# Attention, two feed-forward stages, one core: raw queries and keys asked for one pair sooner, weight slabs in the last third, windows of values issued by ScalarE

### What is the reference?

```python
q_d, k_d, v_d = (mean over 4 neighbours of q, k, v)        # 576 -> 144 positions, 64 wide
out_up = np.repeat(sm_attn(q_d, k_d, v_d), 4, axis=2)
mask = np.abs(pos[:, None] - pos[None, :]) < 4
scores = np.where(mask, scale * q @ k.T, -1e9)
out = out_up + softmax(scores) @ v                         # attn_out
x = attn_out as (2304, 512)
h = x @ w_in                                               # 512 -> 2048
x = (h * np.tanh(softplus(h))) @ w_out                     # 2048 -> 512
e_idx = argmax(x @ w_gate + modality_bias[modality_id])
out[mask] = gate_w * (np.maximum(x[mask] @ w1[e], 0) @ w2[e])   # one of 8 experts a token
```

### Which lines change?

The last raw queries and keys are asked for one period earlier, and the order of the first transfers is another. The windows of values are issued by ScalarE, behind the exponential of the local scores. Eight slabs instead of ten are loaded during attention, all from pair 10 on, and the other eight behind it. The high and low parts of x get memory of their own and are made in pairs 6 to 9, one quarter a pair, and not in pair 14.

```diff
-        NWA = 10
+        NWA = 8
@@ memory: xh and xl stand ahead of attention's tiles @@
-        LOAD_SLAB = (2, 4, 6, 8, 12, 12, 13, 13, 14, 14)
+        LOAD_SLAB = (10, 11, 12, 12, 13, 14, 14, 15)
+        SPLIT_SLAB = (11, 12, 13, 14)
 
         def slabs_hi(p):
-            return [j for j in range(IN_ATT) if LOAD_SLAB[j] + 1 == p]
+            return [j for j in range(IN_ATT) if SPLIT_SLAB[j] == p]
 
         def slabs_lo(p):
-            return [j for j in range(IN_ATT) if LOAD_SLAB[j] + 2 == p]
-
-        SPLIT_X = 14
+            return [j for j in range(IN_ATT) if SPLIT_SLAB[j] + 1 == p]
+
+        SPLIT_X = 6
@@ SyncE @@
             load_raw(0, 0)
             load_raw(0, 1)
             load_raw(1, 0)
+            load_raw(1, 1)
             load_pooled(0)
-            load_windows(0)
-            load_raw(1, 1)
+            load_pooled(1)
+            load_raw(2, 0)
             for p in range(NPAIR):
-                if p:
-                    load_windows(p)
-                if p // 2 + 2 < NQUAD:
-                    load_raw(p // 2 + 2, p % 2)
-                if p + 1 < NPAIR:
+                if 0 < p < NPAIR - 1:
                     load_pooled(p + 1)
+                g, is_k = p // 2 + 2 + p % 2, 1 - p % 2
+                if g < NQUAD:
+                    load_raw(g, is_k)
@@ GpSimd @@
-                        if p == SPLIT_X + 1:
-                            pool.wait_ge(x_lo, NK)
+                        wait(pool, x_lo, min(p - SPLIT_X, NK))
...
-                if p == SPLIT_X:
-                    x_part_lo(0)
+                if SPLIT_X <= p < SPLIT_X + NK:
+                    x_lo_of(0, p - SPLIT_X)
@@ ScalarE @@
+            def load_windows(p):
+                wait(act, pv, 3 * p - 3)
+                for h in range(2):
+                    act.dma_start(vwin[:, p % 2, 1:LT - 1, h, :], window_rows(p, h, True)).then_inc(vwin_in[p % 2], 16)
+                    act.dma_start(vwin[:, p % 2, 0:LT:LT - 1, h, :], window_rows(p, h, False)
+                                  ).then_inc(vwin_in[p % 2], 16)
...
                 exp_local(p)
+                if p:
+                    load_windows(p)
                 if t:
                     turned_copy(*t[1], TURN_BANK)
...
+            load_windows(0)
...
             for p in range(NPAIR):
-                if p == SPLIT_X:
+                if SPLIT_X <= p < SPLIT_X + NK:
                     act.wait_ge(x_out, 3 * (H // 2))
-                    act.wait_ge(turned, 6 * NQUAD)
-                    act.wait_ge(pool_scored, SPLIT_X)
-                    x_part_hi(0)
+                    x_hi_of(0, p - SPLIT_X)
                 period(p)
```

More of the change, by code:

```diff
@@ L119, in build @@
         WA = alloc(early, "WA", [P, NWA * SLAB], F32R)
+        xh = alloc(early, "xh", [P, NK, TB], F32R)
+        xl = alloc(early, "xl", [P, NK, TB], F32R)
         att = ExitStack()
@@ L148, in build @@
         WB = alloc(early, "WB", [P, (NF - NWA) * SLAB], F32R)
-        xh = alloc(early, "xh", [P, NK, TB], F32R)
-        xl = alloc(early, "xl", [P, NK, TB], F32R)
         gh = alloc(early, "gh", [P, 2, TB], F32R)
@@ L412, in load_raw @@
                                      rows_of(src, g, s, h)).then_inc(raw_in[is_k][g % 2], 16)
[L414 to L419, removed]
             def load_pooled(p):
@@ L563, in period, with x_lo_of @@
                     split_lo(j)
+            def x_lo_of(i, kk):
+                pool.wait_ge(x_hi, i * NK + (kk + 1))
+                pool.tensor_tensor(xl[:, kk, :], xT[:, ds(i * TB + kk * N, TB)], xh[:, kk, :].bitcast(F32),
+                                   ALU.subtract).then_inc(x_lo, 1)
             def x_part_lo(i):
                 for kk in range(NK):
-                    pool.wait_ge(x_hi, i * NK + (kk + 1))
-                    pool.tensor_tensor(xl[:, kk, :], xT[:, ds(i * TB + kk * N, TB)], xh[:, kk, :].bitcast(F32),
-                                       ALU.subtract).then_inc(x_lo, 1)
+                    x_lo_of(i, kk)
             pool.wait_ge(later_clear, 2)
@@ L722, in _, with x_hi_of @@
                     turned_copy(0, is_k, c, FIRST_TURN[is_k][c])
+            load_windows(0)
+            def x_hi_of(i, kk):
+                act.copy(xh[:, kk, :], xT[:, ds(i * TB + kk * N, TB)]).then_inc(x_hi, 1)
             def x_part_hi(i):
@@ L726, in x_part_hi @@
                 for kk in range(NK):
-                    act.copy(xh[:, kk, :], xT[:, ds(i * TB + kk * N, TB)]).then_inc(x_hi, 1)
+                    x_hi_of(i, kk)
             for p in range(NPAIR):
-                if p == SPLIT_X:
+                if SPLIT_X <= p < SPLIT_X + NK:
                     act.wait_ge(x_out, 3 * (H // 2))
-                    act.wait_ge(turned, 6 * NQUAD)
-                    act.wait_ge(pool_scored, SPLIT_X)
-                    x_part_hi(0)
+                    x_hi_of(0, p - SPLIT_X)
                 period(p)
```

### What does the profiler show before the change?

How to read it: one execution, slowest core, us unless ns; L and a number is a source line. 1 busy time by engine, 2 the same in 40 slices (tenths; PEclk the granted TensorE clock), 3 DMA queues, 4 the chain that set the end, 5 groups by cost and what they waited for, 6 DMA issues and landing times.

```text
span 860.9 us, 15748 instructions
## 1 busy us (share of the span) xinstructions
PE 811.1 (94%) x5245; PEld 705.8 (82%) x5246; DVE 449.1 (52%) x895; ACT 380.9 (44%) x754; POOL 194.6 (23%) x208
## 2 busy tenths in 40 slices
PE   5888988999999999999999999996999999999994
PEld 4777877899899899889989989985778888888883
DVE  6887785798555555565555555687631111111110
ACT  3566655676544544554454454660432222222221
POOL 2656576674100200100020020003111111111110
PEclk9899797999999999999999999997999999999998
DMA  9999999220100000000000003121521111111110
GB/s 144 157 170 157 166 163 201 83 67 1 38 1 0 1 37 0 0 37 0 0 37 0 0 0 108 53 75 37 183 86 49 37 42 44 43 41 37 48 37 15
DMA packets 87663, 51.43 MB, mean 60 GB/s; under 512 B 63936, under 2 KB 76736, under 8 KB 87616
## 3 DMA queue, kind: packets, MB, share of 16 engines
q1 hardware_dynamic: 84496, 40.87, 24.4%
q0 software_dynamic: 3120, 9.96, 3.5%
HBM read 41.38 MB, written 9.70 MB: 59 GB/s over the span
## 4 chain that ended last, share of the span: by engine, by line
PE 79%; SPq 5%; DVE 5%; DMA 3%; issue 3%; ACT 2%; POOL 2%; DVEq 0%; ACTq 0%; POOLq 0%
PE ps L1587 8%; PE ps L1589 8%; PE ps L1588 8%; PE ps L1465 8%; PE ps L1466 8%; PE ps L1467 8%; PE ps L1422 7%; PE ps L1427 7%; PE ps L1421 7%; SPq L411 3%; PE ps L1610 2%; PE ps L1482 1%; DMA kraw<-in_k_dram 1%; PE ps L1577 1%; PE ps L1359 1%
## 5 line engine op out<-in xcount | busy, mean ns | idle before, releaser
L748 ACT ACTIVATE Eb<-ps 128x384 f32<-128x384 f32 x96 | 47.0, 490 | 135.4 <-PE ps L1427 132.7
L1074 DVE TENSOR_SCALAR Tb<-Eb 128x384 f32<-128x384 f32 x96 | 43.0, 448 | 119.8 <-ACT Eb L748 119.8
L568 POOL TENSOR_TENSOR xl<-xT,xh 128x384 fp32r<-128x384 f32 x24 | 26.4, 1131 | 279.8 <-ACT xh L727 279.8
L1422 PE MATMUL ps<-xh,WA 128*128 128x384 f32 x240 | 81.4, 339 | 0.0
L1421 PE MATMUL ps<-xh,WA 128*128 128x384 f32 x240 | 81.1, 338 | 0.0
L1084 DVE TENSOR_TENSOR Eb<-Eb,Rb 128x384 f32<-128x384 f32 x96 | 57.8, 602 | 35.8 <-ACT Rb L755 35.5
L753 ACT ACTIVATE Rb<-Tb 128x384 f32<-128x384 f32 x96 | 50.5, 526 | 53.3 <-DVE Tb L1076 53.3
L1262 DVE TENSOR_TENSOR hTl<-ps,hTh 128x1024 fp32r<-128x1024 f32 x19 | 23.3, 1224 | 96.7 <-ACT hTh L834 96.7
L1465 PE MATMUL ps<-WA,gh 128*128 128x512 f32 x180 | 72.8, 405 | 0.5 <-DVE xT L980 0.5
L1467 PE MATMUL ps<-WA,gl 128*128 128x512 f32 x180 | 71.2, 395 | 0.0
L1466 PE MATMUL ps<-WA,gh 128*128 128x512 f32 x180 | 71.1, 395 | 0.0
(11 more groups left out here) (228 smaller groups left out, 1898.2 us busy)
## 6 DMA issues: line engine op xcount, KB each, us to landing
wsraw<-in_moe_w_dram SPq DMA_DIRECT2D x32, 256.0 KB, 3.6
qraw<-in_q_dram SPq DMA_DIRECT2D x32, 144.0 KB, 5.1
kraw<-in_k_dram SPq DMA_DIRECT2D x32, 144.0 KB, 5.3
vdraw<-in_v_dram SPq DMA_DIRECT2D x16, 288.0 KB
y_rows<-yrow SPq DMA_DIRECT2D x6, 768.0 KB, 3.6
vwin<-in_v_dram SPq DMA_DIRECT2D x32, 122.5 KB
Wraw<-in_moe_w_in_dram SPq DMA_DIRECT2D x10, 256.0 KB, 5.2
Wraw<-in_moe_w_out_dram SPq DMA_DIRECT2D x10, 256.0 KB, 7.4
```

The costliest lines, as they stand in the source:

```text
L1422: pe.matmul(dst, lo, xh[:, kk, :], start=False, stop=False)
```

### How fast was the old version?

| what | value |
| --- | --- |
| time, median of 3 runs | 859.97 us (859.52 to 863.88) |
| profiled execution: time, span | 862.66 us, 860.9 us |
| TensorE busy | 811.1 us (94%) |
| VectorE, ScalarE, GpSimd busy | 449.1, 380.9, 194.6 us |
| TensorE's granted clock, mean | 0.971 |
| DMA | 51.43 MB in 87663 packets, 63936 of them under 512 B |
| PE waits for kraw, qraw, vwin up to 250 us | 6.3 + 1.7, 6.9, 2.7 us |

### What was predicted before the run?

Attention was taken to be ordered by SyncE's never-free queue and full DMA, with added issues lengthening the ScalarE-TensorE loop. +8 us over fourteen pairs, less 2 at the start and 1 for x's split: +5 us, 865 us, range 850 to 877.

### Did it help?

The kernel now needs 0.71% more time.

| | time, us | ratio to before, 95% interval |
| --- | --- | --- |
| before | 860.28 (859.52 to 863.88) | |
| after | 867.73 (865.96 to 870.19) | 1.0071 (1.0050 to 1.0093) |

The change makes the kernel slower by 0.5 to 0.9%. The ratio is not the quotient of the two medians: by it the loss is 6.1 us, by the medians 7.4 us. An execution over 1.5% above the fastest of its kernel counts as slow and is left out of the ratios; of all runs told here only that of 863.93 us has such, two of twelve. The execution that the profile shows took 865.96 us, the shortest of the five after; that of before took 862.66 us.

A forecast was written before the change was run, and what follows sets the result against it.

The forecast's parts named there:

- SyncE's queue is never free, so what leaves it is a relief: Attention stage, SyncE: issues follow without a gap, 7.4 us a pair before any slab; 2.1 us a pair leaves it.
- The issue time sits in the loop between ScalarE and TensorE: Between local exponential and second turned copy: ScalarE is serial there, so added issues lengthen its loop with TensorE.
- 1.5 to 2.0 us of issues make the pairs 8.7 to 9.2 us: Attention pairs: the loop takes about 7.2 us without the wait for keys, 8.7 to 9.2 us with the issues.
- A mean near 7.9 us a pair before, 8.5 after: Fourteen attention pairs: 8.5 us on average against near 7.9, +8 us, allowing for some overlap of issue and exponential.
- The wait for keys goes: TensorE in attention: its wait for raw keys, 1.0 us in the pair read, should go as raw data comes sooner.
- Two slabs go behind the attention, 1 MB, about 6 us of transfers: Attention's DMA: two slabs, 1 MB, move behind the stage, about 6 us of DMA at 165 GB/s.
- 2 us less at the start: Start of attention: the first keys should land some 2 us earlier, taken off the sum.
- 1 us less for the split of x that leaves pair 14: Pair 14 of attention: moving the split of x out of it takes 1 us off the sum.
- The other side: If an issue costs ScalarE almost nothing: pairs of 7.3 us, kernel near 851 us; faster by over 0.5% given 0.35.

### Why was the prediction right, and where its terms were off?

The prediction was slower by 5 us, 865 us; the kernel took 867.73 us against 860.28, slower by 7.4 us. The cause forecast is the one that the runs show; that the sum of the terms came this near is in part luck.

The main cause is the one it named: the four transfers of the windows of values, moved from SyncE's queue to ScalarE's program. With the windows alone moved the kernel took 869.15 us (before, beside it, 861.6), and with all else of the change kept but the windows back on SyncE 861.77 us. The other two parts cancel: raw data sooner alone 864.70 us, late slabs with the early split of x alone 857.60 us (before, beside them, 861.7).

- SyncE's queue is never free, so what leaves it is a relief: the reading was right, the weight wrong. After the change SyncE waits 54.6 us for GpSimd's sums where it waited 2.8 us, and the time did not fall. The queue didn't set the pace alone; what its relief is worth without the cost on ScalarE was not measured.
- The issue time sits in the loop between ScalarE and TensorE: shown, by transfers that carry next to nothing: eight of 512 B a pair on ScalarE gave 869.71 us, four gave 862.25 us, none 861.77 us. TensorE's wait for ScalarE's copies of the probabilities rose from 2.8 to 8.8 us between four and eight.
- 1.5 to 2.0 us of issues make the pairs 8.7 to 9.2 us: the issues took 2.03 us in a typical pair, but the pair then lasted 8.2 us, since what reads ScalarE's program runs about 1 us ahead of the engine (an issue at 92.36 us, the exponential that stands ahead of it at 93.34 us). I allowed for such an overlap in a half sentence and didn't size it. Four tiny transfers, 1.1 us of issues a pair, cost nothing; eight, 2.1 us a pair, cost 7.5 us over fifteen pairs.
- A mean near 7.9 us a pair before, 8.5 after: this is the term that was mis-sized. By the starts of pairs 2 to 15 the mean was 8.53 us before and 8.81 us after. I had spread the stage over one pair too many. The difference was forecast as 0.6 us a pair, +8 us, and was 0.28 us, 3.6 us over thirteen pairs, in two executions that lie 3.3 us apart. The 3 us taken off for the start and for the split of x brought the sum back near the measured time; that is luck.
- The wait for keys goes: it did, 5.0 us from 20 to 150 us. But the time isn't given back: with raw data sooner as the only edit the kernel was slower by 0.1 to 0.6%, and TensorE waited for copies and windows instead.
- Two slabs go behind the attention, 1 MB, about 6 us of transfers: late slabs with the early split of x, alone, gave 0.3% (0.04 to 0.58%), some 2.7 us. With the windows on ScalarE nothing of that is left (869.25 us). The traces fit one reason: with late slabs alone eight pairs in a row ran at 7.3 to 7.5 us, and with ScalarE's issues as well only the last pair was below 7.5.
- 2 us less at the start: the local scores of pair 2 began 0.7 us sooner (31.27 against 31.96 us).
- 1 us less for the split of x that leaves pair 14: no run moved it alone. Pair 14 lasted 9.9 us before and 7.0 after, but TensorE's wait in it before, 2.0 us, was for windows.
- Not foreseen: the transfers of the gate's small tables now land late, VectorE waits 2.9 us for them and TensorE 4.0 us, and TensorE then runs at 1.2 GHz (granted clock 0.50 from 50 to 58 us), so that two pairs last 12.7 and 10.1 us, 4.8 us more than the same two before. In that execution this is more than the whole 3.6 us by which the thirteen pairs grew. It isn't the main cause all the same: with the windows alone moved VectorE never waited for these tables and the kernel took 869.15 us, and with these transfers issued early in the kernel after the change it took 871.0 us, and TensorE waited 9.4 us for windows.

The other side that the prediction named was 851 us if an issue costs ScalarE almost nothing. No run met that condition with the windows off SyncE. The nearest are those that put the four issues ahead of ScalarE's pause for TensorE, 865.68 us, and 863.93 us with the small tables' transfers early as well.

ScalarE's time alone is enough for a loss of this size: with eight tiny transfers a pair and the windows on SyncE the kernel took 869.71 us. By the traces, one of each kernel, late windows don't explain the loss of the change: from 20 to 150 us TensorE waited 0.9 us for them, and 7.1 us in the faster kernel with the windows back on SyncE. It waited 15.1 us for ScalarE, 6.7 before; 4.0 of the 15.1 are the stall with the small tables.

What stays open: in the kernel before with only the windows moved TensorE waited 11.7 us for windows, and ScalarE stood still 6.6 us for issues. How that loss splits is not shown, since no run changed the moment of the windows' transfers without ScalarE's time.

The Trainium skill, page "DMA: Bandwidth & Descriptors", section "Issuing engines are not separate DMA queues", says that transfers run on the same 16 DMA engines whatever engine issues them, and that issuing from several saves only the time of issuing, usually small beside the transfer itself. The runs agree on the first: from 20 to 150 us 166 GB/s were moved with the windows alone on ScalarE, against 169 before. On the second, small beside a transfer was not small beside the loop: 2.0 us a pair on the engine that carries a loop of 7.4 us were worth 0.8% of the kernel.

### What carries over to other kernels?

In this kernel a transfer issued by a compute engine cost that engine's time only beyond the lead that its instruction reader had, so count the issues' length against the work queued ahead of them: about 1 us a pair was free here, the second one was not. Look for a place where the engine waits for another, and not between two links of a loop (here that gave 865.68 us for 867.73, not clear of noise), and see that no wait for other data stands ahead of them. When a queue is full, ask whether its issues or the bytes behind them fill it. Here a second issuer freed the queue (SyncE stood still some 4 us in a pair) and moved no more bytes a second.

### What did the runs show of the hardware?

The issue of a tiny transfer on ScalarE took 0.265 us (median of 120, 0.20 to 0.48), and that of a windows transfer 0.43 or 0.50 us by its kind (medians of 32), up to 1.5 us while the DMA share was near 1.

An issue in ScalarE's program began about 1 us before the exponential that stands ahead of it there (92.36 and 93.34 us).

A gap of 4.0 us on TensorE in the trace after the change was followed by some 9 us at a granted clock of 0.50 (2.15 us for a group that otherwise took 1.25), so the stall cost more than its own length. Before the change the same followed a wait of 2.0 us for windows: the granted clock was 0.50 from 139 to 148 us.
